# The experts' second products by Strassen's seven products, in an attention kernel with two MLPs

**Trace summary.** How to read it: one execution, slowest core, us unless ns; L and a number is a source line. 1 busy time by engine, 2 the same in 40 slices (tenths; PEclk the granted TensorE clock), 3 DMA queues, 4 the chain that set the end, 5 groups by cost and what they waited for, 6 DMA issues and landing times.

```text
span 614.3 us, 11294 instructions
## 1 busy us (share of the span) xinstructions
PE 606.5 (99%) x4342; PEld 564.8 (92%) x4342; DVE 367.2 (60%) x798; ACT 222.4 (36%) x508; POOL 279.8 (46%) x230
## 2 busy tenths in 40 slices
PE   8899999999999999999999999999999999999998
PEld 6789999999999999988989989989989989989987
DVE  6868496837738787836636536536446446446452
ACT  2668463523533554521421322332332322232210
POOL 5676953560451478962461461452353353350300
PEclk9979999999999999999999999999999999999999
DMA  8852110220120220120220110120120030010012
GB/s 257 280 171 70 69 58 13 69 68 2 70 69 2 70 69 0 69 70 1 69 69 1 70 68 1 45 94 0 34 105 1 15 117 7 0 70 1 1 51 104
DMA packets 15909, 36.92 MB, mean 60 GB/s; under 512 B 2032, under 2 KB 2544, under 8 KB 15856
## 3 DMA queue, kind: packets, MB, share of 16 engines
q1 hardware_dynamic: 15776, 36.05, 17.3%
q10 hardware_dynamic: 80, 0.15, 0.1%
HBM read 33.84 MB, written 2.36 MB: 59 GB/s over the span
## 4 chain that ended last, share of the span: by engine, by line
PE 96%; DMA 2%; DVE 1%; issue 0%; SPq 0%
PE ps L1377 31%; PE ps L1379 31%; PE ps L1378 31%; DMA k_buf<-in_k 2%; PE ps L1320 1%; PE ps L1365 1%; PE ps L1333 1%; DVE k_buf L1123 0%; PE ps L1312 0%; SPq L416 0%; SPq L409 0%; DVE v_end L1128 0%; DVE y L1114 0%; DVE prob L1126 0%; DVE ones L1118 0%
## 5 line engine op out<-in xcount | busy, mean ns | idle before, releaser
L1377 PE MATMUL ps<-xf_hi,wa_hi 128*128 128x288 f32 x672 | 200.1, 298 | 0.0
L1378 PE MATMUL ps<-xf_lo,wa_hi 128*128 128x288 f32 x672 | 198.9, 296 | 0.0
L1379 PE MATMUL ps<-xf_hi,wa_lo 128*128 128x288 f32 x672 | 198.2, 295 | 0.0
L570 POOL TENSOR_TENSOR wb_lo<-raw_b,wb_hi 128x512 fp32r<-128x512 f32 x48 | 61.1, 1305 | 180.0 <-ACT wb_hi L722 180.0
L1377 PEld LDWEIGHTS ps<-xf_hi,wa_hi 128*128 128x128 f32 x672 | 126.6, 188 | 0.9 <-ACT wa_hi L713 0.2
L1378 PEld LDWEIGHTS ps<-xf_lo,wa_hi 128*128 128x128 f32 x672 | 126.7, 189 | 0.5
L1379 PEld LDWEIGHTS ps<-xf_hi,wa_lo 128*128 128x128 f32 x672 | 127.1, 189 | 0.0
L1379 PE MATMUL ps<-wb_hi,h_lo 128*128 128x512 f32 (+1 forms) x292 | 113.0, 387 | 0.0
L1378 PE MATMUL ps<-wb_lo,h_hi 128*128 128x512 f32 (+1 forms) x292 | 113.0, 387 | 0.0
L1377 PE MATMUL ps<-wb_hi,h_hi 128*128 128x512 f32 (+1 forms) x292 | 112.8, 386 | 0.0
L1114 DVE SCALAR_TENSOR_TENSOR y<-ps,p_norm,y 128x512 f32<-128x512 f32 (+1 forms) x64 | 47.5, 742 | 103.0 <-PE ps L1379 103.0
(11 more groups left out here) (91 smaller groups left out, 765.7 us busy)
## 6 DMA issues: line engine op xcount, KB each, us to landing
raw_a<-in_wa SPq DMA_DIRECT2D x48, 256.0 KB, 3.5
raw_b<-in_wb SPq DMA_DIRECT2D x24, 512.0 KB, 4.0
q_buf<-in_q SPq DMA_DIRECT2D x8, 288.0 KB, 4.1
k_buf<-in_k SPq DMA_DIRECT2D x15, 144.0 KB, 3.7
v_loc<-in_v_near SPq DMA_DIRECT2D x4, 512.0 KB, 4.2
result<-y SPq DMA_DIRECT2D x8, 256.0 KB, 2.0
v_str<-in_v_far SPq DMA_DIRECT2D x4, 384.0 KB, 4.6
v_end<-in_v_last SPq DMA_DIRECT2D x4, 64.0 KB, 5.6
```

The lines of the kernel that those rows point to most:

```text
L570: nc.gpsimd.tensor_tensor(wb_lo[:, :, cols], raw_b[:, :, cols], wb_hi[:, :, cols].bitcast(F32), ALU.subtract).then_inc(s_wb_lo, 1)
L1377: nc.tensor.matmul(dst, a_hi, b_hi, start=first, stop=False)
L1378: nc.tensor.matmul(dst, a_hi, b_lo, start=False, stop=False)
L1379: return nc.tensor.matmul(dst, a_lo, b_hi, start=False, stop=last)
```

**Timings so far.**

| what | value |
|---|---|
| time, median of 3 runs | 612.63 us (612.26 to 614.16) |
| the profiled execution: its time, its span | 614.3 us, 614.3 us |
| TensorE matmuls busy | 606.5 us (99%), x4342 |
| VectorE busy | 367.2 us (60%), x798 |
| ScalarE busy | 222.4 us (36%), x508 |
| GpSimd busy | 279.8 us (46%), x230 |
| chain that ended last | TensorE 96%, DMA 2%, VectorE 1% |
| granted TensorE clock from 300 us on | 1.00 |
| VectorE busy in 340 to 380 us (a stretch in the experts) | 21.83 us of 40 |
| GpSimd busy in the same stretch | 19.00 us of 40 |
| last matmul starts at; span ends at | 611.36 us; 614.3 us |

**Task.**

```python
def _moe_ref(x, w_in, w_out):              # 1152x512, 512x2048, 2048x512
    h = np.maximum(x @ w_in, 0.0)
    return (h * h @ w_out).astype(np.float32)

def _moe2_ref(x, domain_probs, w1, w2):    # E = 4, D = 512, F = 1024
    p = domain_probs / (domain_probs.sum(-1, keepdims=True) + 1e-09)
    out = np.zeros((N, D), dtype=np.float32)
    for e in range(E):
        h = np.maximum(x @ w1[e], 0.0)
        out += p[:, e:e + 1] * (h @ w2[e])
    return out
```

**Patch.** The experts' second products become seven Strassen products too. For each block, VectorE makes the four blocks of h times the token's share, in SBUF (`h_raw`), and then the seven sums of them that are wanted, each with a high and a low part of 576 columns. A block's second products are then seven products of two 128 x 288 tiles, 84 matmuls. Their results stay apart as seven parts for each half of the tokens: VectorE adds each of the 14 tiles of a block into `acc` in SBUF over all eight groups, and only at the end are the parts combined (14 additions), transposed by TensorE (48 transposes), copied and stored as 12 tiles of 96 rows. GpSimd makes four sums of the second weights and seven low parts of them, where it had four low parts. The shares are written to DRAM as rows and read back, broadcast over the partitions.

In the experts' first products, sums that VectorE made are now made in PSUM: ScalarE copies M1 to a second pair of banks, products are accumulated onto both, and so on (`first_seed`, `second_seed`). The first MLP is as before, but for the order in which some operands are made ready. The diff, cut to its core:

```diff
+    IN_ORDER = [M1, M2, M6, M5, M7, M3, M4]
+    OUT_ORDER = [M1, M5, M3, M6, M7, M2, M4]
...
+            return 14 * n + 2 * j + u + 1
+        def part_bank(n, j):
+            if n == STEPS - 1:
+                return [PAIR4, PAIR1, PAIR2, PAIR4, PAIR1, PAIR2, PAIR4][j]
+            return [PAIR4, PAIR1, PAIR2, PAIR3, PAIR4, PAIR1, PAIR3][j]
...
+            def out_sums(g):
+                a11, a12, a21, a22 = (raw_c[:, i, :, :] for i in range(4))
+                s1, s2, s3, s4 = (s_form[:, i, :, :] for i in range(4))
+                pool.wait_ge(s_raw_c, 32 * (g + 1))
+                pool.wait_ge(s_wa_hi, FORMS * (MOE1_SUBS + g + 1))
+                pool.wait_ge(s_wa_lo, FORMS * (MOE1_SUBS + g + 1))
+                nc.gpsimd.tensor_tensor(s1, a21, a22, ALU.add).then_inc(s_sc, 1)
+                pool.wait_ge(s_sc, 4 * g + 1)
+                nc.gpsimd.tensor_tensor(s2, s1, a11, ALU.subtract).then_inc(s_sc, 1)
+                pool.wait_ge(s_sc, 4 * g + 2)
+                nc.gpsimd.tensor_tensor(s4, a12, s2, ALU.subtract).then_inc(s_sc, 1)
+                nc.gpsimd.tensor_tensor(s3, a11, a21, ALU.subtract).then_inc(s_sc, 1)
...
+            def first_seed(n, u):
+                act.wait_ge(s_in, in_count(n, M1, u))
+                if n == 0:
+                    act.wait_ge(s_h_lo, 8 * BLOCKS1)
+                elif n == 1:
+                    act.wait_ge(s_h21, u + 1)
+                else:
+                    act.wait_ge(s_acc, part_count(n - 2, 2, u))
+                nc.scalar.activation(ps[:, PAIR2 + u, 0:HT], ps[:, PAIR1 + u, 0:HT], ACT.Copy).then_inc(s_seed1, 1)
+            def second_seed(n, u):
+                act.wait_ge(s_in, in_count(n, M6, u))
+                if n == 0:
+                    act.wait_ge(s_h_lo, 8 * BLOCKS1)
+                elif n == 1:
+                    act.wait_ge(s_c12, u + 1)
+                else:
+                    act.wait_ge(s_acc, part_count(n - 2, 6, u))
+                nc.scalar.activation(ps[:, PAIR3 + u, 0:HT], ps[:, PAIR2 + u, 0:HT], ACT.Copy).then_inc(s_seed2, 1)
+            def fifth_product(n, u):
+                act.wait_ge(s_in, in_count(n, M5, u))
+                if n > 0:
+                    act.wait_ge(s_fc_lo, FORMS * (n - 1) + OUT_ORDER.index(M7) + 1)
+                nc.scalar.activation(h_raw[:, C12, u, :], ps[:, PAIR1 + u, 0:HT], ACT.Copy).then_inc(s_m5, 1)
+            def third_total(n, u):
+                act.wait_ge(s_in, in_count(n, M7, u))
+                if n > 0:
+                    act.wait_ge(s_fc_lo, FORMS * (n - 1) + OUT_ORDER.index(M6) + 1)
+                    act.wait_ge(s_tc, 4 * (n - 1) + 4)
+                nc.scalar.activation(h_raw[:, C22, u, :], ps[:, PAIR2 + u, 0:HT], ACT.Copy).then_inc(s_u3, 1)
...
-            def out_tile(t, i):
-                n = b_count(t) + i - out_tiles(t)[0]
-                e = (t - BLOCKS1) // (2 * EXPERT_SUBS)
-                dve.wait_ge(s_p, 4)
-                for part, d in enumerate(out_parts(t, i)):
-                    dve.wait_ge(s_b, n + part + 1)
-                    src = ps[:, BBANK + (n + part) % 2, d]
-                    if t < BLOCKS1 + 2:
-                        nc.vector.tensor_scalar(out_acc[:, i, d], src, p_norm[:, i, e:e + 1], None, ALU.mult)\
-                            .then_inc(s_y, 1)
-                    else:
-                        nc.vector.scalar_tensor_tensor(
-                            out=out_acc[:, i, d], in0=src, scalar=p_norm[:, i, e:e + 1], in1=out_acc[:, i, d],
-                            op0=ALU.mult, op1=ALU.add).then_inc(s_y, 1)
+            def block_from(n, q, u):
+                k, pair, s_h = (M2, PAIR1, s_h11) if q == C11 else (M4, PAIR2, s_h21)
+                dve.wait_ge(s_in, in_count(n, k, u))
+                if u == 0:
+                    dve.wait_ge(s_share[n % 2], 16 * (n // 4 + 1))
+                    if n > 0 and q == C11:
+                        dve.wait_ge(s_tc, 4 * (n - 1) + 3)
+                        dve.wait_ge(s_fc_lo, FORMS * (n - 1) + OUT_ORDER.index(M5) + 1)
+                    elif n > 0:
+                        dve.wait_ge(s_fc_lo, FORMS * n)
+                nc.vector.scalar_tensor_tensor(out=h_raw[:, q, u, :], in0=ps[:, pair + u, 0:HT], scalar=0.0,
+                                               in1=share_of(n, q), op0=ALU.max, op1=ALU.mult).then_inc(s_h, 1)
+            def block_sum(n, q, u):
+                k, pair, s_copy, s_total = (M5, PAIR1, s_u3, s_c22) if q == C22 else (M3, PAIR3, s_m5, s_c12)
+                dve.wait_ge(s_in, in_count(n, k, u))
+                dve.wait_ge(s_copy, 2 * n + u + 1)
+                nc.vector.tensor_tensor(h_raw[:, q, u, :], ps[:, pair + u, 0:HT], h_raw[:, q, u, :], ALU.add)\
+                    .then_inc(s_total, 1)
+            def block_of_sum(n, q):
+                s_total, s_h = (s_c22, s_h22) if q == C22 else (s_c12, s_h12)
+                dve.wait_ge(s_total, 2 * n + 2)
+                nc.vector.scalar_tensor_tensor(out=h_raw[:, q, :, :], in0=h_raw[:, q, :, :], scalar=0.0,
+                                               in1=share_of(n, q).unsqueeze(1).to_broadcast([P, 2, HT]),
+                                               op0=ALU.max, op1=ALU.mult).then_inc(s_h, 1)
+            def block_form(n, k):
+                if k == M5:
+                    dve.wait_ge(s_h12, n + 1)
+                    dve.wait_ge(s_fc_lo, FORMS * n + OUT_ORDER.index(M1) + 1)
+                    dst, a, b = C11, C12, C11
+                elif k == M7:
+                    dve.wait_ge(s_h22, n + 1)
...
+                    dst, a, b = C22, C22, C11
+                else:
+                    dve.wait_ge(s_tc, 4 * n + 3)
+                    dve.wait_ge(s_fc_lo, FORMS * n + OUT_ORDER.index(M2) + 1)
+                    dst, a, b = C21, C21, C22
+                nc.vector.tensor_tensor(h_raw[:, dst, :, :], h_raw[:, a, :, :], h_raw[:, b, :, :], ALU.subtract)\
+                    .then_inc(s_tc, 1)
+            def form_low(n, j):
+                k = OUT_ORDER[j]
+                dve.wait_ge(s_fc_hi, FORMS * n + j + 1)
+                nc.vector.tensor_tensor(fc_lo[:, k, :, :], h_raw[:, x_form(k), :, :], fc_hi[:, k, :, :].bitcast(F32),
+                                        ALU.subtract).then_inc(s_fc_lo, 1)
+            def add_part(n, j, u):
+                k = OUT_ORDER[j]
+                dst, src = acc[:, n % 2, k, u, :], ps[:, part_bank(n, j) + u, 0:HT]
+                dve.wait_ge(s_part, part_count(n, j, u))
+                if n == STEPS - 2 and k in (M2, M6):
+                    dve.wait_ge(s_comb, {M2: 1, M6: 2}[k])
+                if n == STEPS - 1 and k in (M2, M6, M4):
+                    dve.wait_ge(s_comb, {M2: 8, M6: 9, M4: 14}[k])
+                if n < 2:
+                    if n + j + u == 0:
+                        dve.wait_ge(s_xf_lo, 4 * FORMS)
+                    nc.vector.tensor_copy(dst, src).then_inc(s_acc, 1)
+                else:
+                    nc.vector.tensor_tensor(dst, src, dst, ALU.add).then_inc(s_acc, 1)
+            def combine(step, to, other):
+                c, i = divmod(step, 7)
+                n = STEPS - 2 + c
+                dve.wait_ge(s_comb, step)
+                dve.wait_ge(s_acc, part_count(n, {0: 0, 1: 0, 2: 2, 3: 3, 4: 4, 5: 4, 6: 4}[i], 1))
+                nc.vector.tensor_tensor(acc[:, c, to, :, :], acc[:, c, to, :, :], acc[:, c, other, :, :], ALU.add)\
+                    .then_inc(s_comb, 1)
...
+            for n in range(STEPS):
+                if n == 1:
+                    block_from(0, C21, 0)
+                    block_from(0, C21, 1)
+                    form_low(0, 1)
+                    form_low(0, 2)
+                    block_form(0, M6)
+                elif n > 1:
+                    block_form(n - 1, M4)
+                block_from(n, C11, 0)
+                block_from(n, C11, 1)
+                if n == 0:
+                    form_low(0, 0)
+                elif n == 1:
+                    form_low(0, 3)
+                    form_low(0, 4)
+                    form_low(0, 5)
+                    block_form(0, M4)
+                else:
+                    form_low(n - 1, 6)
+                block_sum(n, C22, 0)
+                block_sum(n, C22, 1)
+                block_of_sum(n, C22)
+                if n == 1:
+                    form_low(0, 6)
+                block_sum(n, C12, 0)
+                block_sum(n, C12, 1)
+                block_of_sum(n, C12)
+                if n == 0:
+                    block_form(0, M5)
+                    block_form(0, M7)
+                    continue
+                block_from(n, C21, 0)
+                block_from(n, C21, 1)
+                m = n - 1
+                add_part(m, 0, 0)
+                form_low(n, 0)
+                add_part(m, 0, 1)
+                block_form(n, M5)
+                if m == STEPS - 2:
+                    combine(0, M2, M1)
+                    combine(1, M6, M1)
+                add_part(m, 1, 0)
```

(185 more changed lines are left out.)

402 lines of the change are left out of this document (262 added, 140 removed).

**Effect.** Run time went up by 12.9%.

The changed kernel takes 691.08 us (median of 4 runs, 689.21 to 693.93) against 612.44 us before: 12.9% slower, ratio 1.129 with a 95% interval of 1.1269 to 1.1311. The prediction said 606.6 us, with a range of 599 to 622.

A forecast was written before the change was run, and what follows sets the result against it. The prediction took TensorE to bound the kernel in the experts, with VectorE as the risk: 612.6 - 17 (narrower second products) + 8 (tail) + 3 (stalls and pipeline start) = 606.6 us, range 599 to 622.

The forecast's parts named there:

- The gain on TensorE: Experts' second products: 84 narrow matmuls in place of 54 wide, 1.05 us less in each of 16 blocks, 17 us in all.
- VectorE against GpSimd: Experts' blocks: two-SBUF operations wait for GpSimd, 0.3 to 0.5 us on each of 13, bringing VectorE to 23 to 25 us.
- The tail: After the last matmuls: adds, 48 transposes, a copy and a store, bound by about 16 us of VectorE work; 8 us more.
- The base: VectorE per block before added waits: 22 PSUM operations of 0.46 us and 13 two-SBUF ones of 0.72 us, 19.4 us.
- 3 us of stalls: Experts' blocks: most hold despite VectorE's waits for GpSimd, some do not; 3 us, the start of the pipeline included.
- the strongest way to a slower kernel: Waits on GpSimd make VectorE the bound in 14 blocks by 1.5 us each: 21 us in place of 3, 625 us.

The follow-up runs named there:

- GpSimd narrow: The changed kernel with the third group's first weights loaded ahead of the shares' stores, and GpSimd on 64 of 512 columns after the experts' first group: 635.01 us.
- the version with the least disturbance: Changed kernel, both third-group loads ahead of the stores, earlier second block of h, GpSimd on 64 columns, few GpSimd reads in the experts' first group: 623.06 us.

**Why the prediction was wrong.**

The kernel got 79 us slower (691.1 against 612.4 us), where 606.6 us had been forecast. The causes, by what their removal gave back: 32 us for small stores placed ahead of weight loads (691.1 to 658.9 us, some 1 us of it from another edit); 36 us for VectorE's operations with two SBUF inputs and GpSimd's instructions holding each other up (29 us in the steady steps and 7 us at the first two blocks, which leaves 623.1 us). By the stages of the profiles, the rest is some 13 us for a longer tail and 4 us at the first two blocks, against 8 us that TensorE gains in the steady steps once nothing disturbs it.

**The gain on TensorE: right in mechanism, and small.** The forecast was that a block's second products take 11.2 us as 84 narrow matmuls in place of 12.25 us as 54 wide ones. With GpSimd cut to 64 columns they take 11.19 us to the hundredth. But the first products of a step then take 11.67 in place of 11.19 us, since some of the matmuls at their start lie 0.19 to 0.29 us apart in place of 0.133 (in the changed kernel the same places are waits for VectorE's adds and for ScalarE's high part of weights), so that a step is 22.9 us against 23.5 before: 0.6 us saved, not 1.05. Over the 14 steps that is 8 us (321.0 against 328.7). In the changed kernel as it is, a step takes 25.1 us.

**The stores of the shares: not in the sum at all.** The forecast put four stores of 4.5 KB at nothing, without a reason. They consist of four-byte elements: one such store took 11.6 us to land, against 1.4 us for the same bytes in runs of 36 bytes. The Trainium skill, DMA: Bandwidth & Descriptors, Rules for kernel authors, says that a non-contiguous last dimension becomes one descriptor for each element. The profile agrees: from 85 to 150 us it has 4799 packets of less than 512 bytes, and the four stores have 4608 elements. They stood, behind a wait for the shares, ahead of the third group's weights: those were asked for at 107.75 us in place of 88.1 and landed up to 22.4 us after their issue, in place of 3.5. GpSimd and then TensorE waited, TensorE 28.0 us. The stores with their wait, put alone into the kernel before, cost 27.7 us; the two loads moved ahead of them gave that back and more. No run parts the wait for the shares from the stores themselves. As an estimate from these traces: with the wait alone, the four loads would go out from 102.2 us on and land by about 107.5 (1.75 us of issuing, 3.5 us to landing, as before), GpSimd would be done 6.5 us later, and TensorE, which ran dry at 112.1 us, would wait about 2 us; the other 26 us are the slow stores. After the pause of 28 us the matmuls of 384 columns started 0.32 us apart up to 144.4 us, where they start 0.173 us apart in other blocks: the granted clock was 0.50 (1.2 GHz, the lower level) from 120 to 143 us, and 1.00 from 145 us on.

**VectorE against GpSimd: the mechanism was seen, its price was not drawn.** The prediction named the waits of two-SBUF operations for GpSimd's instructions, put them at 0.3 to 0.5 us on each of 13 in a block on top of 19.4 us, and reached 23 to 25 us a block for VectorE, more than TensorE's 22.4. The added waits were about right: the three kinds took 0.18, 0.53 and 0.22 us longer than with GpSimd narrow, 7, 4 and 2 times a block, 3.8 us together, 0.29 us on each. The base was too high: with GpSimd narrow VectorE is busy for 17.6 us in a step, since its operations follow each other sooner than they last (eight of 0.75 us in 5.4 us). In the changed kernel it is busy for 21.2 of the 24.9 us of a step.

The step that failed is the next one, "Most blocks should hold, some won't: I count 3 us of stalls". By the forecast's own figures no block holds, an engine of 23 to 25 us in a step of 22.4 us. By the measured ones every step was lost though VectorE's busy time stayed under 22.4 us: its in-order queue also stood idle 3.5 us a step, 2.5 of them for a copy by ScalarE that comes late in the step (34.5 us in 13.7 steps), so its slack was not usable. The stalls in the steady steps were 29 us in place of 3. The case given as the strongest way to a slower kernel, 21 us for it, was in fact the likely case for the steady steps.

That it is the pairing of the two, and not GpSimd's load or the length of VectorE's operations, is shown: against GpSimd, 576 columns with two SBUF inputs took 1.61 us, and with the second input in PSUM 0.68 us, as alone; and the kernel before with as many GpSimd instructions as the changed one took 612.2 against 611.7 us, since its VectorE reads PSUM almost everywhere. The change moved h from PSUM to SBUF, and that is what made GpSimd matter. The Trainium skill, SBUF — State Buffer, Who interferes with whom, states this rule: a VectorE instruction with two SBUF inputs contends with a GpSimd instruction that reads SBUF, not with one that only writes it. These runs agree, the last part too: where GpSimd filled tiles with zeros in place of most of its reads, VectorE's subtractions beside it took 0.76 in place of 1.59 us, and the first two blocks' products fell from 34.1 to 26.0 us. The same page of the Trainium skill has the loser blocked for the whole instruction. Here both engines lost, and less than that: eight instructions of each, 5.4 and 9.8 us by themselves, 15.2 together, were over in 12.9 and 14.1 us.

**The first two blocks: missed.** Only 3 us were allowed for stalls and the start together. The first products of the two blocks took 35.3 us against 22.4: GpSimd is busiest just then (35.59 of 36 us), and no second products run between them that would give VectorE time. With most of GpSimd's reads gone 3.6 us of the 12.9 are left. Moving VectorE's second block forward gave 1.6 us of it (35.8 to 34.1 us).

**The tail: 8 us forecast, about 14.6 measured.** From the last two blocks' second products to the end the kernel got 12.5 us longer. The forecast also had these two blocks 2.1 us faster, so in its terms the tail grew by 14.6 us. It was forecast as bound by VectorE, with its additions of 576 columns. That is a small part: with all 14 of them cut to one column in 288 this stage took 36.8 in place of 39.9 us. The rest, as the trace shows it: TensorE's transposes between the products (4 of them add 0.43 us to products of 1.60), a wait of 3.9 us for the first combined parts (2.3 us with the additions cut), some matmuls at the lower clock behind it (a granted clock of 0.66 from 670 to 675 us), and 4.5 us from the last transposes to the end. The split among these was not tried one by one.

What stays open is that split of the tail. In the version with the least disturbance, 623.1 us, the stages of the profiled execution differ from those of the kernel before with more GpSimd instructions (a span of 610.1 us) by 2.1 us up to the experts, 3.6 us at their first two blocks, -7.6 us in the 14 steps and 13.6 us in the tail, 11.7 us in all, where the medians are 10.7 us apart.

**What to carry to other kernels.**

Before moving operands from PSUM to SBUF, count VectorE's instructions that will then read two SBUF tiles, and GpSimd's instructions in the same stretch: each GpSimd instruction cost VectorE 0.93 us here when both engines had nothing else to do, and each such VectorE operation took 0.29 us more in the kernel. Cutting GpSimd's work in four only made GpSimd late (24.8 us slower here). When the forecast busy time of a second engine passes that of the bound engine, it is the new bound in every step, and it has to be priced as such; and its own waits in its queue belong to that time (3.5 us a step here). Price every small transfer by its elements, and look at what is queued behind it and at what it waits for: 18 KB of stores cost 28 us because a weight load stood behind them.

**What the runs showed of the hardware.**

- VectorE, 128 x 576, fp32, two SBUF inputs: 0.68 us alone, 1.61 us against GpSimd; second input in PSUM: 0.68 us either way. Against eight GpSimd instructions, eight operations of 576 columns took 12.91 us and sixteen of 288 columns 14.53 us; with operations that read PSUM in between, those with two SBUF inputs lasted 1.15 us.
- GpSimd loses as well: its 128 x 512 subtraction took 1.23 us alone and 1.64 to 1.71 us in the steady steps of the changed kernel. Cut in four, a piece of 128 x 128 took 0.49 to 0.95 us in the same steps, so that four pieces are dearer than one.
- fp32r matmuls on the higher clock level: 0.227 us between starts for 512 columns, 0.173 for 384 and 0.133 for 288. The differences are 0.42 us for 1,000 columns, with some 0.013 us fixed for each matmul (an estimate from these three). 84 matmuls in place of 54 pay it more often, which takes part of Strassen's saving of one column in eight.
- A store of 1152 four-byte elements: 11.6 us to landing; of the same bytes in 36-byte runs: 1.4 us. A 256 KB load issued right behind four of the former landed 22.4 us after its issue, in place of 3.5.
- Behind a gap of 4.2 us in TensorE's work, 288-column matmuls started 0.24 us apart, not 0.133, from 256.2 to 261.2 us (a granted clock of 0.50, 1.2 GHz, from 256 to 260 us), and behind that at the higher level again. This was in the kernel with the first weights ahead of the stores.
